# Row maxima of attention scores as paired 64-row products

## The diff under test

The chunks of heads 2 to 15 contract over 64 rows, the query's high part with the keys' high part alone; the low part is no longer in the maxima. Two neighbouring chunks form a group: one takes rows 0 to 63 (queries from `q2`), the other rows 64 to 127 (queries from `q1`), each into its own bank. VectorE reads both banks with one reduction, and the next group is filled after that read. Head 1 keeps products over 128 rows, in groups too. For this `q2` has three buffers and is filled with the high part for three heads ahead. The maxima are turned by one transpose over 128 partitions, and the row is moved by four DMAs in place of one. Groups are placed one to a step (none at step 3). The first warming products run on row halves.

```diff
-FIRST_CHUNKS = (...)
-CHUNKS = ((1, 0), (2, 0), (1, 1), (0, 0), (1, 1), (2, 1), (1, 0), (1, 0), (2, 1))
+FIRST_GROUPS = (1, 2, 1, 0, 1, 1, 1, 1, 1)
+GROUPS = (1, 1, 1, 0, 1, 1, 1, 1, 1)
...
-            q2 = [sa(f"q2_{i}", [P, QP], F32R) for i in range(2)]
+            q2 = [sa(f"q2_{i}", [P, QP], F32R) for i in range(3)]
...
+        def group_chunks(g):
+
+            return range(2 * g, min(2 * g + 2, NCH))
...
             def spread_row(m):
...
-                sp.dma_start(q2[par][D:D + 1, :].bitcast(F32).rearrange("o (t c) -> o t c", c=P),
-                             row_turned[0:QT, par, :]).then_inc(row_spread, 16)
+                row = q2[m % 3][D:D + 1, :].bitcast(F32).rearrange("o (t c) -> o t c", c=P)
+                for b in range(0, P, SQUARE):
+                    sp.dma_start(row[:, :, b:b + SQUARE], row_turned[b:b + QT, par, :]).then_inc(row_spread, 16)
...
-                    spread_q2(n + 2)
...
                     spread_q1(n + 3)
+                    spread_q2(n + 3)
...
+            def warm_halves(times):
+
+                for _ in range(times):
+                    for rows, half in ((slice(0, D), 0), (slice(D, 2 * D), 1)):
+                        pe.matmul(po[:, half, 0:HQ], ph[rows, 0, 0:P], ph[rows, 0, 0:HQ], start=True, stop=True)
...
-            def max_chunk(n, j):
-
-                at, (t, c) = chunk_count(n, j), divmod(j, 3)
-                wait(pe, m_read, at - 1)
-                if j == 0:
+            def max_group(n, g):
+
+                at = group_count(n, g)
+                if g == 0:
                     pe.wait_ge(kh_spread, 64 * (n + 1))
                     pe.wait_ge(q1_spread, 64 * (n + 1))
-                pe.matmul(pm[:, at % 2, 0:MC], q1[:, n % 3, t * P:t * P + P], kh[n % 3][:, c * MC:c * MC + MC],
-                          start=True, stop=True).then_inc(m_filled, 1)
+                    if n > 1:
+                        pe.wait_ge(q2_spread, 16 * (n + 1))
+                wait(pe, m_read, at)
+                if n > 1:
+                    sides = ((slice(0, D), q2[n % 3][0:D, :]), (slice(D, 2 * D), q1[D:2 * D, n % 3, :]))
+                else:
+                    sides = ((slice(0, 2 * D), q1[:, n, :]),) * 2
+                for bank, j in enumerate(group_chunks(g)):
+                    (t, c), (rows, queries) = divmod(j, 3), sides[bank]
+                    mm = pe.matmul(pm[:, bank, 0:MC], queries[:, t * P:t * P + P],
+                                   kh[n % 3][rows, c * MC:c * MC + MC], start=True, stop=True)
+                mm.then_inc(m_filled, 1)
...
-                    for head, j in chunks_at(n, kt, 0):
-                        max_chunk(head, j)
+                    for head, g in groups_at(n, kt):
+                        max_group(head, g)
                     pv(n, kt)
-                    for head, j in chunks_at(n, kt, 1):
-                        max_chunk(head, j)
...
-                dve.tensor_reduce(part_max[:, par, j:j + 1], pm[:, at % 2, 0:MC], AX.X, ALU.max).then_inc(m_read, 1)
+                dve.tensor_reduce(part_max[:, par, chunks[0]:chunks[-1] + 1], pm[:, 0:len(chunks), 0:MC],
+                                  AX.X, ALU.max).then_inc(m_read, 1)
...
-                for b in range(0, P, SQUARE):
-                    turn = dve.transpose(row_turned[:, par, b:b + SQUARE],
-                                         row_max[b:b + SQUARE, par, :].bitcast(F32))
-                turn.then_inc(max_ready, 1)
+                dve.transpose(row_turned[:, par, :], row_max[:, par, :].bitcast(F32)).then_inc(max_ready, 1)
...
             for n in range(HEADS):
                 for kt in range(KT):
-                    if SPLIT_PLACE[kt] == 0:
-                        split_ahead(n, kt)
...
+                    for head, g in groups_at(n, kt):
+                        max_group(head, g)
+                    split_ahead(n, kt)
```

More of the change, by code:

```diff
@@ L22 @@
 FIRST_ORDER = ((0, 3), (6, 9), (12, 13), (1, 2), (4, 5), (7, 8), (10, 11), (14,))
-EARLY_CHUNKS = (3, 4)
-EARLY_SPLIT = 2
-FIRST_CHUNKS = (((2, 0), (3, 2), (0, 1), (0, 1), (1, 0), (1, 1), (0, 0), (2, 0), (2, 1)), ((1, 0), (2, 0), (2, 0), (1, 0), (1, 1), (2, 1), (1, 0), (1, 0), (2, 0)), ((2, 1), (2, 0), (1, 0), (1, 0), (1, 1), (1, 0), (1, 1), (1, 0), (2, 1)))
-CHUNKS = ((1, 0), (2, 0), (1, 1), (0, 0), (1, 1), (2, 1), (1, 0), (1, 0), (2, 1))
-SPLIT_PLACE = (2, 1, 0, 1, 2, 1, 1, 2, 1)
+EARLY_GROUPS = (2, 2)
+EARLY_SPLIT = 1
+FIRST_GROUPS = (1, 2, 1, 0, 1, 1, 1, 1, 1)
+GROUPS = (1, 1, 1, 0, 1, 1, 1, 1, 1)
 INVERT_AT = 4
@@ L107, in build @@
             row_max = sa("row_max", [P, 2, SQUARE], F32R)
-            row_turned = sa("row_turned", [SQUARE, 2, P])
+            row_turned = sa("row_turned", [P, 2, SQUARE])
             po = pa("po", [P, 2, 512])
@@ L134, in build @@
         preset_pad, first_rounded = sem("preset_pad"), sem("first_rounded")
-        q2_preset, kl_preset, vt_preset = [[sem(f"{name}_preset{i}") for i in range(2)] for name in ("q2", "kl", "vt")]
+        q2_preset = [sem(f"q2_preset{i}") for i in range(3)]
+        kl_preset, vt_preset = [[sem(f"{name}_preset{i}") for i in range(2)] for name in ("kl", "vt")]
         preset_row, row_reduced, row_spread = sem("preset_row"), sem("row_reduced"), sem("row_spread")
@@ L233, in score_ap, with step_groups, groups_at, group_count @@
             return score_bank(n, kt)[:, :, 0:HQ]
[L235 to L244, removed]
-                if head < HEADS:
-                    yield head, c % NCH
-        def chunk_count(n, j):
-            return NCH * (n - 1) + j
+        def step_groups(n):
+            return GROUPS if n else FIRST_GROUPS
+        def groups_at(n, kt):
+            begun = sum(EARLY_GROUPS) + sum(sum(step_groups(h)) for h in range(n)) + sum(step_groups(n)[:kt])
+            for g in range(begun, begun + step_groups(n)[kt]):
+                head = 1 + g // NG
+                if head < HEADS:
+                    yield head, g % NG
+        def group_count(n, g):
+            return NG * (n - 1) + g
+        def group_chunks(g):
+            return range(2 * g, min(2 * g + 2, NCH))
         def at_step(table, task, n, kt):
@@ L337, in spread_q2 @@
                 sp.wait_ge(q1_spread, 64 * (m + 1))
-                sp.wait_ge(q2_preset[m % 2], 1)
-                wait(sp, s_filled, slot_count(m - 2, KT - 1))
-                move(q2[m % 2][top, 0:SQ], q1[low, m % 3, 0:SQ]).then_inc(q2_spread, 16)
+                sp.wait_ge(q2_preset[m % 3], 1)
+                wait(sp, s_filled, slot_count(m - 3, KT - 1))
+                move(q2[m % 3][top, 0:SQ], q1[low, m % 3, 0:SQ]).then_inc(q2_spread, 16)
             def spread_kh(m, rows=(top, low)):
@@ L361, in spread_row @@
                 par = m % 2
-                sp.wait_ge(q2_preset[par], 1)
+                sp.wait_ge(q2_preset[m % 3], 1)
                 sp.wait_ge(max_ready, m)
-                sp.dma_start(q2[par][D:D + 1, :].bitcast(F32).rearrange("o (t c) -> o t c", c=P),
-                             row_turned[0:QT, par, :]).then_inc(row_spread, 16)
+                row = q2[m % 3][D:D + 1, :].bitcast(F32).rearrange("o (t c) -> o t c", c=P)
+                for b in range(0, P, SQUARE):
+                    sp.dma_start(row[:, :, b:b + SQUARE], row_turned[b:b + QT, par, :]).then_inc(row_spread, 16)
             def gather_sums(m):
@@ L406, in _ @@
             spread_q1(2)
+            spread_q2(2)
             load_w(w_in[0][0], 0, 0, 0)
@@ L505, in scores @@
                 if kt == 0:
-                    wait(pe, row_spread, 16 * (n + 1))
+                    wait(pe, row_spread, 64 * (n + 1))
                     wait(pe, kl_spread, 32 * (n + 1))
@@ L514, in scores @@
                     pe.matmul(out, kh[n % 3][:, kt * P:kt * P + P], q1[:, n % 3, q], start=True, stop=False)
-                    mm = pe.matmul(out, kl[par][:, kt * P:kt * P + P], q2[par][:, q], start=False, stop=True)
+                    mm = pe.matmul(out, kl[par][:, kt * P:kt * P + P], q2[n % 3][:, q], start=False, stop=True)
                 mm.then_inc(s_filled, 1)
@@ L534, in _ @@
             pe.wait_ge(warm_set, 1)
-            warm(WARM_FIRST)
+            warm_halves(WARM_FIRST // 2)
             pe.wait_ge(preset_pad, 1)
@@ L541, in _ @@
             pe.wait_ge(first_read, NG - 1)
-            for j in range(2):
-                max_chunk(1, j)
+            max_group(1, 0)
             warm(WARM_ROW)
@@ L548, in _ @@
             pe.wait_ge(kl_preset[0], 2)
-            for j in range(2, EARLY_CHUNKS[0]):
-                max_chunk(1, j)
+            for g in range(1, EARLY_GROUPS[0]):
+                max_group(1, g)
             for kt in range(AHEAD - 1):
                 scores(0, kt)
-            for j in range(EARLY_CHUNKS[0], sum(EARLY_CHUNKS)):
-                max_chunk(1, j)
+            for g in range(EARLY_GROUPS[0], sum(EARLY_GROUPS)):
+                max_group(1, g)
             scores(0, AHEAD - 1)
@@ L611, in _ @@
             wait_scored(pe, HEADS, -1)
```

(38 more changed lines are left out.)

## The program it belongs to

```python
# q, k, v: (2, 8, 1152, 64), 16 heads in all
q_pool = q.reshape(B, H, S // 2, 2, D).mean(axis=3)          # 576 queries a head
scores = scale * np.matmul(q_pool, k.transpose(0, 1, 3, 2))  # 576 x 1152
scores = scores - np.max(scores, axis=-1, keepdims=True)
attn = np.exp(scores)
attn = attn / (np.sum(attn, axis=-1, keepdims=True) + 1e-09)
x = np.matmul(attn, v)                                       # to (1152, 512)
# then two layers, 512 -> 2048 -> 512, float32:
h = x @ w_in;  g = h * np.tanh(log1p(exp(h)));  x = g @ w_out
h = x @ w_in2; g = np.where(h > 0, h, exp(h) - 1);  out = g @ w_out2
```

## Baseline

| what | value |
|---|---|
| time, median of 3 | 661.08 us |
| span of the profiled execution | 659.6 us |
| TensorE busy | 651.3 us (99%) |
| VectorE busy | 408.1 us (62%) |
| ScalarE busy | 397.4 us (60%) |
| GpSimd busy | 401.8 us (61%) |
| maxima products (L500) | 225, mean 346 ns, 71.6 us, 13.0 to 236.9 us |
| maxima reductions (L868) | 225, mean 549 ns, 117.4 us |

### One profiled run, no edit

One profiled execution on the slowest core, in us unless ns is written; L12 is line 12 of the kernel. 1 busy time (PEld: TensorE's weight loads), 2 busy tenths in 40 slices (PEclk: granted clock), 3 DMA queues, 4 the chain that ended last, 5 costly groups with the idle time before them and its releaser, 6 DMA issues.

```text
span 659.6 us, 12301 instructions
## 1 busy us (share of the span) xinstructions
PE 651.3 (99%) x4028; PEld 640.3 (97%) x4028; DVE 408.1 (62%) x642; ACT 397.4 (60%) x740; POOL 401.8 (61%) x354
## 2 busy tenths in 40 slices
PE   8899999999999999999999999999999999999998
PEld 7799999999999999999999999999999999999997
DVE  8787888888887853878688767874433232223222
ACT  7888989888988887667465447764433222222220
POOL 6677797979788684989645455986344422222221
PEclk9999999999999999999999999999999999999999
DMA  6656766675576511312200001222212010001001
GB/s 179 184 154 179 192 181 180 179 213 169 160 188 173 149 44 43 83 65 80 49 0 0 0 16 49 81 65 64 65 65 65 17 48 0 0 0 48 1 1 48
DMA packets 35365, 57.32 MB, mean 87 GB/s; under 512 B 7467, under 2 KB 12662, under 8 KB 35318
## 3 DMA queue, kind: packets, MB, share of 16 engines
q1 hardware_dynamic: 35318, 56.72, 30.4%
HBM read 33.29 MB, written 2.40 MB: 54 GB/s over the span
## 4 chain that ended last, share of the span: by engine, by line
PE 93%; DMA 2%; DVE 2%; SPq 1%; ACT 1%; issue 1%; POOL 0%; DVEq 0%; ACTq 0%
PE pH L586 10%; PE py L601 10%; PE pH L585 10%; PE py L600 10%; PE py L602 10%; PE pH L587 10%; PE pm L500 6%; PE po L529 6%; PE ps L514 6%; PE po L530 5%; PE po L531 5%; PE ps L515 5%; DVE part_max L862 1%; SPq L327 1%; DMA k_pack<-kP 1%
## 5 line engine op out<-in xcount | busy, mean ns | idle before, releaser
L1140 POOL TENSOR_TENSOR gl<-fg,gh 128x384 fp32r<-128x384 f32 x96 | 97.3, 1013 | 162.0 <-ACT gh L794 158.5
L868 DVE TENSOR_REDUCE part_max<-pm 128x1 f32<-128x384 f32 x225 | 117.4, 549 | 29.6 <-PE pm L500 28.6
L971 DVE RECIPROCAL fr<-fd 128x384 f32<-128x384 f32 x48 | 122.5, 2552 | 19.2 <-ACT fd L779 18.2
L586 PE MATMUL pH<-xl,win_h 128*128 (+1 forms) x384 | 128.3, 334 | 0.0
L587 PE MATMUL pH<-xh,win_l 128*128 (+1 forms) x384 | 128.3, 334 | 0.0
L585 PE MATMUL pH<-xh,win_h 128*128 (+1 forms) x384 | 128.3, 334 | 0.0
L602 PE MATMUL py<-gh,wout_l 128*128 128x384 f32 x384 | 128.3, 334 | 0.0
L600 PE MATMUL py<-gh,wout_h 128*128 128x384 f32 x384 | 128.3, 334 | 0.0
L601 PE MATMUL py<-gl,wout_h 128*128 128x384 f32 x384 | 128.3, 334 | 0.0
L1073 POOL TENSOR_TENSOR pl<-p,ph 128x576 fp32r<-128x576 f32 x64 | 91.3, 1433 | 39.5 <-ACT p L703 39.5
L697 ACT ACTIVATE ph<-ps 128x576 fp32r<-128x576 f32 x144 | 93.6, 650 | 27.3 <-PE ps L515 23.7
(11 more groups left out here) (86 smaller groups left out, 1266.4 us busy)
## 6 DMA issues: line engine op xcount, KB each, us to landing
kh<-k_hi SPq DMA_DIRECT2D x58, 144.0 KB, 3.1
w_raw<-w_in SPq DMA_DIRECT2D x32, 256.0 KB, 2.7
w_raw<-w_out SPq DMA_DIRECT2D x32, 256.0 KB, 2.6
q_raw<-qT SPq DMA_DIRECT2D x16, 288.0 KB, 3.1
k_pack<-kP SPq DMA_DIRECT2D x16, 288.0 KB, 3.2
v_raw<-v SPq DMA_DIRECT2D x16, 288.0 KB, 3.6
kl<-k_pack SPq DMA_DIRECT2D x32, 144.0 KB, 2.4
q<-q SPq DMA_DIRECT2D x16, 144.0 KB, 2.5
```

Source lines behind the costliest of these rows:

```text
L586: pe.matmul(out, hi, xb, start=False, stop=False)
L868: dve.tensor_reduce(part_max[:, par, j:j + 1], pm[:, at % 2, 0:MC], AX.X, ALU.max).then_inc(m_read, 1)
L971: dve.reciprocal(fr[:, b, :], fd[:, b, :]).then_inc(r_ready, 1)
```

## Timing with the edit

New time over old: 1.0374, so slower.

The changed kernel takes 686.01 us (684.2 to 686.5) against 661.25 us for the kernel before in the same session: a ratio of 1.0374 (95% interval 1.0362 to 1.0386), 24.8 us slower. The profiled execution has a span of 682.4 us.

The account below looks back on a forecast made before the run. The prediction took TensorE to set the pace in the stretch of the sixteen heads, busy all 45.00 us. Pairs save 17 us, 40% of it taken as lost: 661 - 10 = 651 us, range 641 to 676 us.

Parts of the forecast that it names:

- The gain of the pair: Maxima products on TensorE, heads 2 to 15: side-by-side pairs take 1.36 us a head, not 2.55, 1.19 us less.
- strongest way to the other side: TensorE runs empty entering and leaving row halves: 2 x 0.16 us per group, 36 us, about 680 us; slower 0.31.
- the gain of 17: TensorE's path over heads 2 to 15: 14 x 1.19 = 17 us less from pairs running side by side.
- some steps of slack: Added row transfers and the earlier copy of the query's high part have spare steps; no separate size given.
- VectorE's read of two banks and ScalarE's load: In the heads, TensorE waits for the 0.95 us read and ScalarE reaches some 98%; among losses taken as 40% of 17 us.

## Looking back

### Why the kernel became slower, and where the prediction went wrong

**The main cause** is what TensorE pays for going from products over all 128 rows to products over 64-row halves and back. With the row's way kept as it was, the kernel took 666.2 us when its groups contracted over 128 rows and 685.1 us when they were pairs over 64 rows: 19 us for the form of the products alone. Single 64-row products put into the otherwise untouched kernel before took it from 661.2 to 719.6 us. The whole loss of 24.8 us divides like this, to 0.1 us: 0.9 us (within the spread of the runs) go when the row's old way is put back, 19.0 us more when the products contract over 128 rows again, and 4.8 us (666.2 against 661.4) are the rest of the change, the groups and the query's earlier copy. A pair between products over 128 rows holds TensorE for 0.57 us, 0.16 to 0.18 of it for its columns and 0.4 for going in and out; two products over 128 rows hold it for 0.34 us.

**The gain of the pair was right, the sum put its price at nothing.** The forecast took 8 x 0.17 = 1.36 us a head for the maxima in place of 2.55 us, on the assumption that row halves can stand between whole-column products for nothing. Side by side they do run: both products on the same half took 701.0 us instead of 686.0, and every group computed twice added 17.5 us, 0.16 us a group. But a head's maxima now take 8 x 0.57 = 4.6 us, 2.0 us more and not 1.19 us less. This is the step that failed. The forecast named it as its strongest way to the other side, at 0.16 us for each direction and 680 us in all, and gave it less than one chance in three. The timeline shows three places for it: 0.23 us instead of 0.13 into the pair, 0.37 instead of 0.17 out of it, and 0.24 instead of 0.13 behind the first product after it, 0.4 us together where the forecast's other way had 0.32. That this other way, 36 us less the gain of 17, gives just the measured 19 us is partly luck: the price per group was too low, and 9 us of the true one are hidden (below).

The Trainium skill ("TensorEngine Tiling (Array Packing)", section Tiling Modes, Key Properties) says that a change of tiling mode drains TensorE; the trace agrees, with 112 idle stretches before the weight loads of the 64-row groups, 18.6 us in all. On the way out there are 98 more, 18.1 us. That these loads no longer run ahead of their products is seen in the trace: at the group that was looked at they start within 0.01 us of them, and in the stream over 128 rows 0.13 us before; how the 0.4 us divides between running empty and loading weights was not tried.

**Why 19 us and not 28.** By the timeline, 98 pairs at 0.23 us and 14 single chunks at 0.40 us more make 28 us. The stream over 128 rows had standstills that a longer stream fills. With four DMAs for the row the products' form made only 12.3 us (686.0 against 673.7), so 16 us were hidden. Computing the groups over 128 rows twice hid about as much there: it cost 20.4 us where 210 products at 0.165 us are 35 us. With one DMA for the row, TensorE's weight loads no longer wait for it (8.1 us before), and 9 us remain hidden. The weight loads' listed waits other than those of the switches are then 17.1 us with groups over 128 rows and 7 to 10.5 us with pairs (the upper figure counts waits for ScalarE that fall on the way out). This fits in size; no run takes these standstills away one by one.

**The row was not slack.** The forecast gave the four DMAs of the turned row "some steps of slack". With one transpose and four DMAs alone, the kernel before took 667.5 us instead of 661.2. Each issue takes the queue 0.67 us, four of them 1.9 us more than the single one, VectorE gives 0.6 us of it back, and weight loads waited 6.8 us for it in all. With groups over 128 rows this was worth 7.5 us (673.7 against 666.2), in the changed kernel 0.9 us, because there the pairs slow TensorE and the row is nearly in time (1.2 us of waits).

**The query's copy three heads ahead**, together with the new wait for it, costs 3 us with groups over 128 rows: 666.2 us with both, 663.2 us without that wait and with the copy asked for later. With the early copy the queue of DMA issues stands still for 19.5 us in 14 waits until the copy's source has landed. Whether the early copy costs anything without the wait was not measured.

**VectorE's read of two banks and ScalarE's load** were to take back 7 of 17 us. In the changed kernel they took nothing: with VectorE reading a quarter of the columns the time was 685.3 us against 686.0, and ScalarE's busy time fell from 40.67 to 36.22 us in 45. These limits would only have bitten once the kernel was faster, and it was not.

### What to carry to other kernels

Count the changes of form, not the columns: here each visit to the row halves from a stream over 128 rows costs 0.4 us, and a pair saves 0.16 us. By these numbers a gain needs three pairs in a row (break-even at 2.5, an estimate; no run had that many), and the two banks of PSUM for the maxima allow one. In a stream over 128 rows a 64-row product of 384 columns holds TensorE for 0.57 us and one over all rows for 0.17 us. Before splitting a small DMA into four to save an engine's time, look at who waits for the last of them, and test each part of a change alone, in more than one surrounding: the row's four DMAs cost 6.3 us in the kernel before, 7.5 us beside groups over 128 rows, and only 0.9 us where the pairs hid them.

### What the runs showed of the hardware

- A 64-row product by itself, between products over 128 rows, costs as much as a pair: 0.83 us from the product before it to the second behind it, where 0.27 us are usual. The Trainium skill ("TensorE: Matmul & The Clock Gate", in Part 3 on packing small matmuls) says that weight loads overlap with running products only where the row groups differ. In this trace they do overlap between products over all 128 rows (a load of 0.19 us starts at 120.21 us, under a product that runs from 120.20 to 120.50 us); into and out of the halves they start together with their own product, after 0.17 and 0.19 us of idle time.
- A contraction over 96 rows behaves as one over 128: 0.13 us in, 0.18 us out, and 675.6 us against 673.7 us.
- A transpose of 128 by 32 takes VectorE 211 ns, one of 32 by 32 takes 200 ns. The small DMAs of the row take 0.67 us of the queue each, the one that carried all four 0.745 us.
